# Five of the second layer's twelve input tiles transposed by VectorE instead of TensorE

## What was changed

Tiles 6, 8, 9, 10 and 11 are no longer transposed by TensorE. VectorE does it in `turn_rows`, in 16 instructions per tile, ahead of the unit's first `add_out`: each takes 32 tokens and, in four groups, 128 of the 512 columns, and writes four turned squares of 32x32 to the same PSUM bank as before. Tile 7 stays with TensorE. VectorE's part of the operands (`second_x`) moves from behind the third `add_out` to behind the fourth. ScalarE and GpSimd wait on a new semaphore for the five tiles.

```diff
+        s_turn = sem("x2_rows_turned_by_vector")
...
+        TURNED = (6, 8, 9, 10, 11)
+
+        def x2T_made(t):
+            if t in TURNED:
+                return s_turn, TURNED.index(t) + 1
+            return s_TX2, t + 1 if t < 6 else 7
...
-                    pool.wait_ge(s_TX2, t - 1)
+                    pool.wait_ge(*x2T_made(t - 2))
...
-                act.wait_ge(s_TX2, t + 1)
+                act.wait_ge(*x2T_made(t))
...
+            def turn_rows(t):
+                p = max(t - 7, 0)
+                dve.wait_ge(s_yg[t % 2], (t // 2 + 1) * 16)
+                dve.wait_ge(s_a11, p + 2)
+                dve.wait_ge(s_a, 5 * p + 10)
+                rows = x2[:, t % 2, 0:DM].rearrange("p (k j c) -> p k j c", j=4, c=32)
+                turned = by_k(x2T_ps(t))
+                for i in range(4):
+                    for j in range(4):
+                        last = dve.transpose(turned[32 * j:32 * j + 32, :, 32 * i:32 * i + 32], rows[32 * i:32 * i + 32, :, j, :])
+                last.then_inc(s_turn, 1)
...
                 make_a(n)
                 if n < UNITS - 1:
+                    for t in X2_AT.get(n - 1, ()):
+                        if t in TURNED:
+                            turn_rows(t)
                     for i in range(6):
                         add_out(n - 1, i)
                         for t in X2_AT.get(n - 1, ()):
-                            if i == 2:
+                            if i == 3:
                                 second_x(t)
...
                         for t in X2_AT.get(n, ()):
-                            transpose_x2(t)
+                            if t not in TURNED:
+                                transpose_x2(t)
```

## The program it belongs to

```python
def reference(...):
    # clustered attention (2 batches x 8 heads, 768 tokens, width 64), then
    x = attn_out.transpose(0, 2, 1, 3).reshape(1536, 512)
    x = _moe_ref(x, w_gate, w1, w2)           # 8 experts, top 1: 512 -> 1024 -> 512
    a = x @ w_a                               # layer two: 512 -> 1536
    b = x @ w_b
    return (a * b @ w_out).astype(np.float32) # 1536 -> 512
```

## The kernel as it stood

| | |
|---|---|
| time, median of 3 runs | 783.7 us (783.6 to 783.89) |
| profiled execution | 784.22 us, span 782.4 us |
| TensorE matmuls, busy | 771.8 us, 99% of the span |
| VectorE busy | 571.8 us, 73% |
| ScalarE busy | 404.5 us, 52% |
| GpSimd busy | 546.6 us, 70% |
| chain that ended last, by engine | PE 91%, issue 3%, DVE 2%, POOL 1%, DMA 1%, ACT 1% |
| TensorE clock granted | 9 tenths or more in every slice |

### Profiler output for the unedited kernel

One profiled execution on the slowest core, in us unless ns is written; L12 is line 12 of the kernel. 1 busy time (PEld: TensorE's weight loads), 2 busy tenths in 40 slices (PEclk: granted clock), 3 DMA queues, 4 the chain that ended last, 5 costly groups with the idle time before them and its releaser, 6 DMA issues.

```text
span 782.4 us, 14029 instructions
## 1 busy us (share of the span) xinstructions
PE 771.8 (99%) x4532; PEld 685.5 (88%) x4533; DVE 571.8 (73%) x944; ACT 404.5 (52%) x802; POOL 546.6 (70%) x451
## 2 busy tenths in 40 slices
PE   8999999999999899999999999999999999999997
PEld 4999999999998588888888888899999999999996
DVE  5988988988998898999863607256666766665575
ACT  6878878878887434434334444253434443333330
POOL 6888988988984264546355545597787989768742
PEclk9999999999999999999999999999999999999999
DMA  7474364364234386888774221123122124222202
GB/s 193 131 190 107 102 173 120 101 156 131 68 95 119 86 274 206 245 250 250 234 225 139 85 65 51 58 81 109 68 62 86 60 76 161 60 77 56 79 1 80
DMA packets 50495, 96.12 MB, mean 123 GB/s; under 512 B 18144, under 2 KB 20192, under 8 KB 50448
## 3 DMA queue, kind: packets, MB, share of 16 engines
q1 hardware_dynamic: 43712, 78.80, 34.2%
q0 software_dynamic: 3856, 11.33, 4.9%
q10 hardware_dynamic: 2880, 5.39, 1.9%
HBM read 82.72 MB, written 11.30 MB: 120 GB/s over the span
## 4 chain that ended last, share of the span: by engine, by line
PE 91%; issue 3%; DVE 2%; POOL 1%; DMA 1%; ACT 1%; POOLq 0%; SPq 0%; DVEq 0%; ACTq 0%
PE bank L1959 10%; PE bank L1958 10%; PE bank L1957 10%; PE bank L2030 9%; PE bank L1990 9%; PE bank L1779 8%; PE bank L1997 4%; PE bank L2034 4%; PE bank L1742 4%; PE bank L1763 4%; PE bank L1796 4%; PE bank L1798 3%; PE bank L1820 2%; PE bank L2004 2%; PE bank L1702 2%
## 5 line engine op out<-in xcount | busy, mean ns | idle before, releaser
L799 POOL TENSOR_TENSOR hT_lo<-hT_raw,hT_hi 128x512 fp32r<-128x512 f32 x38 | 55.9, 1471 | 78.1 <-ACT hT_raw L1031 78.0
L1250 DVE TENSOR_TENSOR pT_lo<-bank,pT_hi 128x384 fp32r<-128x384 f32 x192 | 99.7, 550 | 9.5 <-ACT pT_hi L956 9.1
L956 ACT ACTIVATE pT_hi<-bank 128x384 fp32r<-128x384 f32 x192 | 87.9, 492 | 35.9 <-PE bank L1779 33.0
L1282 DVE TENSOR_REDUCE neg_max<-bank 128x1 f32<-128x768 f32 x96 | 91.4, 953 | 17.8 <-PE bank L1763 17.2
L1779 PE MATMUL bank<-ident,probs 128*128 128x128 f32 x576 | 94.1, 276 | 0.3 <-DVE pT_lo L1250 0.3
L976 ACT ACTIVATE probs<-bank,neg_max 128x768 f32<-128x768 f32 x96 | 86.9, 905 | 5.8 <-DVE neg_max L1282 5.1
L1779 PEld LDWEIGHTS bank<-ident,probs 128*128 128x128 f32 x576 | 74.8, 151 | 6.2 <-issue 0.8
L2030 PE MATMUL bank<-w_split,hT_hi 128*128 (+1 forms) x304 | 79.5, 403 | 0.0
L482 DVE TENSOR_TENSOR w_split<-stage,w_split 128x1024 fp32r<-128x1024 f32 x56 | 76.6, 1371 | 1.8
L1990 PE MATMUL bank<-w_split,xT_hi 128*128 (+1 forms) x304 | 77.3, 396 | 0.1
L1567 DVE SCALAR_TENSOR_TENSOR out_acc<-bank,gate,out_acc 128x512 f32<-128x512 f32 x60 | 44.6, 750 | 33.0 <-PE bank L1959 33.0
(11 more groups left out here) (340 smaller groups left out, 2135.3 us busy)
## 6 DMA issues: line engine op xcount, KB each, us to landing
stage<-w SPq DMA_DIRECT2D x64, 512.0 KB, 4.6
q_raw<-qT SPq DMA_DIRECT2D x32, 192.0 KB, 3.7
k_raw<-kT SPq DMA_DIRECT2D x32, 192.0 KB, 3.9
stage<-w_a SPq DMA_DIRECT2D x12, 512.0 KB, 3.3
stage<-w_b SPq DMA_DIRECT2D x12, 512.0 KB, 3.3
stage<-w_out SPq DMA_DIRECT2D x12, 512.0 KB, 3.7
sorted_y<-y_sb ACTq DMA_DIRECT2D x19, 257.0 KB, 4.4
q_pair<-qT SPq DMA_DIRECT2D x8, 384.0 KB, 4.8
```

The lines of the kernel that those rows point to most:

```text
L956: act.activation(pT_hi[:, half, part * GT:(part + 1) * GT, j * P:(j + 1) * P], pT_ps[part].rearrange("p (k q) -> p k q", q=P), ACT.Copy).t ...
L1250: dve.tensor_tensor(pT_lo[dst], pT_ps[part].rearrange("p (k q) -> p k q", q=P), pT_hi[dst].bitcast(F32), ALU.subtract).then_inc(s_pl, 1)
L1282: dve.tensor_reduce(neg_max[:, qt % 2:qt % 2 + 1], scores[qt % 2][:, 0:S], AX_X, ALU.max, negate=True).then_inc(s_max, 1)
```

## Timing with the edit

Slower: a run takes 0.86% more time than it did.

The changed kernel takes 790.78 us (789.83 to 791.1, five runs) against 783.7 us before: a ratio of 1.0086, 95% interval 1.0075 to 1.0096, so 7.1 us slower. The forecast was 781.5 us, and faster.

A forecast was written before the change was run, and what follows sets the result against it. TensorE was taken to bound the kernel, with 91% of the chain that ended last; five tiles' transposes at 0.44 us take off 2.2 us and VectorE's turns fit without cost, giving 781.5 us, range 781.0 to 785.0.

The forecast's parts named there:

- What TensorE saves: TensorE's queue: without its four transposes a tile costs 0.44 us less, 2.2 us for five tiles, all on the path setting the end.
- The price of a turn: VectorE, ahead of the unit's first add_out: 16 instructions per tile at 0.2 to 0.24 us each, 3.2 to 3.8 us per tile.
- The rival: VectorE's turns step by 0.33 us, 5.3 us per tile; TensorE waits 1.4 us in five units; 788.5 us; chance of slower 0.21.
- The room before TensorE waits: Before TensorE's fifth output tile, which needs the bank the first add_out empties: up to about 3.9 us per tile costs nothing.

## Looking back

### Why the prediction was wrong

**Main cause.** VectorE makes sixteen turns of 32 partitions by 128 columns per tile, and each reads from or writes to another group of 32 partitions than the one before. Such an instruction does not overlap its predecessor, so the turns step by 0.337 us and hold VectorE for 5.4 us. The unit's first `add_out` stands behind them, it empties the PSUM bank that TensorE's fifth output tile needs, and TensorE stands idle there for 1.0 us in unit 0 and 1.45 us in each of units 1 to 4. The idle time adds up to 6.8 us. Its cost is somewhat more, since the matmuls on both sides no longer overlap: from the third last sum of a to the next unit's, unit 2 takes 24.54 us, against 22.82 us when the same turns are written to the partitions they were read from and don't hold TensorE back, and unit 0 24.58 against 23.23 us. So five units lose about 4 x 1.72 + 1.35 = 8.2 us, the twenty transposes taken away give back 2.2 to 2.4 us, and the rest is about 6 us, near the 6.4 us between the two spans. (The medians differ by 7.1 us; the profiled execution of the kernel before, at 784.22 us, was 0.5 us above its median.)

**What TensorE saves: right.** The prediction took 0.44 us per tile off TensorE's queue, 2.2 us in all, from the step of the matmuls around the four transposes. With only eight of the sixteen turns made, VectorE was done in 2.7 us, TensorE nowhere waited for `add_out`, and the kernel took 781.15 us against 783.54 us before: 2.4 us saved. The saving is real, and all of it lay on the path that sets the end.

**The price of a turn: the step that failed.** The prediction estimated 0.2 to 0.24 us per instruction, from the step of 256-column instructions of VectorE (0.33 us), and so 3.2 to 3.8 us per tile, which would have fitted before the fifth output tile; measured were 0.337 us and 5.4 us. The size by columns was not wrong: turns of 128 partitions and the same 128 columns step by 0.20 us. What failed is that the row it was taken from was one of instructions that all start on the same partitions and overlap: they last 0.42 us and step by 0.33 us. The sixteen turns last 0.324 us and step by 0.337 us: each waits for the end of the one before. With each square written to the partitions that it was read from, and so the partitions changed only every fourth turn, the same sixteen turns took 3.65 us and the kernel 782.21 us against 783.93 us. With the two loops exchanged, so that the partitions read changed every time and those written every fourth time, they took 5.37 us again and the kernel 790.5 us. Nor is it the move of a square to other partitions as such: the squares on the diagonal, which stay where they are, wait in the changed kernel like the others.

The Trainium skill (VectorE: DVE Perf Modes, Two Vector instructions with no wait between them) has this as a rule: an instruction is held until all earlier ones have finished when an input or its output starts in another group of 32 partitions than the last one in that memory. By that rule all but the first of the sixteen turns are held, in either order of the loops, and three of sixteen where squares stay on their partitions; the traces agree, at 5.36, 5.37 and 3.65 us.

**The rival's price was right, its reason was not.** The prediction's sentence on the other side had a turn step by 0.33 us because turning 4-byte data would cost as much as 256 columns, and gave 788.5 us. But copies in place of the turns, with the same places, still stepped by 0.306 us and the kernel took 787.22 us: turning itself costs 0.03 us. That 0.33 us came near the measured 0.337 us is a coincidence, the step of larger instructions that overlap beside that of smaller ones that don't. The chance of slower stood at 0.21 and the range ended at 785.0 us, below the rival's own time.

**The room before TensorE waits: a little too large.** The prediction let a tile take 3.9 us before it would cost anything. With 5.4 us it should then have cost 5.4 - 3.9 = 1.5 us in a unit, but matmul to matmul the step at the fifth output tile grew from 0.23 to 580.17 - 578.33 = 1.84 us, by 1.6 us, and the next step by another 0.1 us. The missing parts are small gaps at each hand-over: the turns started 573.97 - (573.28 + 0.56) = 0.13 us behind the sum before them, and the matmul behind the wait stepped by 0.34 instead of 0.23 us. So the room is about 5.4 - 1.7 = 3.7 us. Turns of 3.65 us in all just fit, without a wait of TensorE in the trace.

**Where it stands, not how much it is.** VectorE was busy for 73% of the span before and 75% after, so the share tells nothing. With all sixteen turns moved two sums ahead, into a gap where VectorE sat idle, the wait at the fifth output tile fell to 0.2 us in units 1 to 4, and each of them was 1.3 us shorter, with the same work. That kernel as a whole still took 789.18 us, because in its unit 0 TensorE's remaining transpose of tile 7 waited 3.7 us for a sum that now stood behind the turns, and shortly behind that stand TensorE's granted clock fell to 1.2 GHz for 3.4 us, which cost some 1.6 us more. In the changed kernel, where TensorE stood for 1.45 us at most in these units, the clock stayed at its upper level of 2.4 GHz. With a looser wait for tile 7 it might come near the kernel before; that was not tried.

### What to carry to other kernels

When many small instructions replace one, don't take their price from the step of larger ones of the same engine: look whether those overlap (a step shorter than the duration), and whether the new ones would. On VectorE here, 128 columns step by 0.20 us on unchanged partitions and by about 0.31 to 0.34 us when the partitions read or written change. And work given to an engine with idle time costs what it delays: place it by the first of its results that the limiting engine waits for, and look for every other reader of what is pushed back.

### What the runs showed of the hardware that was not expected

- A 32x128 float32 turn on VectorE from SBUF to PSUM lasts 0.324 us when the partitions change from one instruction to the next and 0.271 to 0.291 us when they stay; a copy of the same shape on changing partitions lasts 0.292 us.
- A turn of 128 partitions and 128 columns steps by 0.20 us, so one instruction does four times the squares of a 32-partition one in less time; but its squares stay on their own partitions, and a whole 128x128 transpose needs the others too.
- On TensorE the four 128x128 transposes of a tile took only 0.44 us of its queue, a twelfth of what VectorE's sixteen turns took (5.4 us).
- With all turns moved two sums ahead, TensorE stood idle for 3.72 us, worked at its full clock for 1.2 us, and then had a granted clock of 1.2 GHz for 3.4 us, in which its matmuls stepped by 0.42 instead of 0.23 us. In the changed kernel no such fall followed the stands of 1.0 and 1.45 us.
